# Weight layout in SBUF: high and low parts element by element in one tile instead of in tiles of their own

**Profiler page.** One profiled execution on the slowest core, in us unless ns is written; L12 is line 12 of the kernel. 1 busy time (PEld: TensorE's weight loads), 2 busy tenths in 40 slices (PEclk: granted clock), 3 DMA queues, 4 the chain that ended last, 5 costly groups with the idle time before them and its releaser, 6 DMA issues.

```text
span 1117.4 us, 24067 instructions
## 1 busy us (share of the span) xinstructions
PE 1112.0 (100%) x9732; PEld 1014.9 (91%) x9732; DVE 899.8 (81%) x966; ACT 633.1 (57%) x688; POOL 40.4 (4%) x39
## 2 busy tenths in 40 slices
PE   9999999999999999999999999999999999999998
PEld 8999999999999999999999999999999999999997
DVE  8897888878888787887878878788787887876776
ACT  7765655555555555555555555465555655546544
POOL 5332000000000000000000000000000000000000
PEclk9999999999999999999999999999999999999999
DMA  4310010100101001010010100001000010000000
GB/s 179 108 55 1 1 34 0 33 0 0 33 0 33 0 0 33 0 33 0 0 33 0 33 0 4 29 0 33 0 27 6 0 33 0 10 5 11 6 2 29
DMA packets 10664, 22.48 MB, mean 20 GB/s; under 512 B 1424, under 2 KB 1424, under 8 KB 10640
## 3 DMA queue, kind: packets, MB, share of 16 engines
q1 hardware_dynamic: 10496, 22.12, 6.0%
q10 hardware_dynamic: 144, 0.01, 0.0%
HBM read 15.83 MB, written 6.29 MB: 20 GB/s over the span
## 4 chain that ended last, share of the span: by engine, by line
PE 99%; DMA 0%; ACT 0%; issue 0%; DVE 0%
PE h_ps L753 31%; PE acc_a L767 31%; PE acc_b L775 21%; PE h_ps L760 16%; PE h_ps L788 0%; PE h_ps L929 0%; DMA taps<-tap_w 0%; PE acc_a L929 0%; PE acc_a L848 0%; PE acc_a L822 0%; PE acc_b L830 0%; PE acc_b L842 0%; PE acc_a L823 0%; PE acc_b L824 0%; PE acc_a L829 0%; ACT out_a L477 0%
## 5 line engine op out<-in xcount | busy, mean ns | idle before, releaser
L358 ACT CAST g_hi<-hidden 128x1024 fp32r<-128x1024 f32 x254 | 267.3, 1052 | 351.0 <-DVE hidden L589 238.0
L610 DVE TENSOR_TENSOR g_lo<-hidden,g_hi 128x1024 fp32r<-128x1024 f32 x254 | 310.8, 1224 | 126.5 <-ACT g_hi L358 126.4
L753 PE MATMUL h_ps<-in_hi_a,win_hi_a 64*128 64x512 f32 x1012 | 390.8, 386 | 0.0
L767 PE MATMUL acc_a<-g_hi,wout_hi_a 64*128 64x512 f32 x1012 | 390.8, 386 | 0.0
L767 PE MATMUL acc_a<-g_hi,wout_lo_a 64*128 64x512 f32 x1012 | 390.8, 386 | 0.0
L753 PE MATMUL h_ps<-in_hi_a,win_lo_a 64*128 64x512 f32 x1012 | 390.8, 386 | 0.0
L753 PE MATMUL h_ps<-in_lo_a,win_hi_a 64*128 64x512 f32 x1012 | 390.7, 386 | 0.0
L775 PE MATMUL acc_b<-g_hi,wout_b 64*128 64x512 f32 x1012 | 350.4, 386 | 0.0
L767 PE MATMUL acc_a<-g_lo,wout_hi_a 64*128 64x512 f32 x1012 | 310.1, 386 | 0.0
L775 PE MATMUL acc_b<-g_lo,wout_b 64*128 64x512 f32 x1012 | 310.1, 386 | 0.0
L584 DVE SCALAR_TENSOR_TENSOR hidden<-hidden,h_ps 128x1024 f32<-128x1024 f32 x126 | 153.8, 1221 | 59.9 <-ACT hidden L348 59.7
(11 more groups left out here) (119 smaller groups left out, 1216.7 us busy)
## 6 DMA issues: line engine op xcount, KB each, us to landing
xwin_a<-x_win SPq DMA_DIRECT2D x16, 259.0 KB, 2.7
raw_in<-w_in SPq DMA_DIRECT2D x8, 512.0 KB, 3.7
out_t<-out_a SPq DMA_DIRECT2D x16, 256.0 KB, 2.9
xwin_b<-x_win SPq DMA_DIRECT2D x15, 259.0 KB, 3.0
raw_out<-w_out SPq DMA_DIRECT2D x8, 384.0 KB, 3.6
out_t<-out_b SPq DMA_DIRECT2D x16, 128.0 KB, 2.3
xnext_b<-x_win SPq DMA_DIRECT2D x1, 259.0 KB, 4.2
taps<-tap_w ACTq DMA_DIRECT2D x1, 7.0 KB, 2.7
```

Source lines behind the costliest of these rows:

```text
L358: nc.scalar.copy(g_hi[:, g % PARTS, :], hidden[:, g % 2, :]).then_inc(hi_ready, 1)
L610: nc.vector.tensor_tensor(g_lo[:, g % PARTS, :], hidden[:, g % 2, :], g_hi[:, g % PARTS, :].bitcast(F32), ALU.subtract).then_inc(lo_ready, 1)
L753: return nc.tensor.matmul(bank(g, c), w[HALVES[r], columns(g, c)], x[HALVES[r], :], start=start, stop=c == 0 and r == 1 and term == 2)
L767: return nc.tensor.matmul(acc_a[acc][:, :], w[HALVES[r], g * CPG + c, :], x[HALVES[r], g % PARTS, c * TOK:(c + 1) * TOK], start=g == 0 and ...
```

**Old kernel.**

- median of 3 runs: 1120.0 us
- lowest run: 1119.5 us
- span of the profiled execution: 1117.4 us
- PE (matmuls) busy: 1112.0 us, 9732 of them
- PEld (weight loads) busy: 1014.9 us, 9732 of them
- VectorE busy: 899.8 us
- ScalarE busy: 633.1 us
- GpSimd busy: 40.4 us, all before 112 us
- granted TensorE clock: 1.00 in every stretch of the span

**Computes.**

```python
def _attn_ref(x, weight):
    ...
    x_unf = x_pad[:, idx, :].reshape(B, S, K, H, group)
    out = np.einsum('hk,bskhg->bshg', w, x_unf)
    return out.reshape(B, S, D).astype(np.float32)

def _moe_ref(x, w_in, w_out):
    h = x @ w_in
    relu6 = np.clip(h + 3.0, 0.0, 6.0)
    g = h * relu6 / 6.0
    return (g @ w_out).astype(np.float32)

def _moe2_ref(x, w_in, w_out):
    h = x @ w_in
    alpha = 1.0
    g = np.where(h > 0.0, h, alpha * (np.exp(np.minimum(h, 0.0)) - 1.0))
    return (g @ w_out).astype(np.float32)
```

**Modification.** Eight weight tiles (high and low parts of w_in's first 128 rows, "a", and of its doubled last 64 rows, "b", for each of the two networks) and four w_out tiles become five tiles. For the first network the two parts of w_in a alternate element by element (a step of 8 bytes from column to column), while w_in b and w_out keep each part contiguous, both in one tile. For the second network all four parts of w_in alternate (a step of 16 bytes), and the two parts of w_out a alternate (8 bytes). `wout_b` is as before. Every matmul, wait, semaphore and copy has the same operands and order; only the addresses differ, in the weight loads of TensorE and in what ScalarE and GpSimd write when they split the weights.

```diff
--- before.py
+++ after.py
@@ -80,12 +80,11 @@
         three = sb("three", [P, 1])
         sb("filler", [P, 320])
 
-        win_hi_a = [sb(f"win_hi_a{m}", [P, FF], F32R) for m in range(2)]
-        win_lo_a = [sb(f"win_lo_a{m}", [P, FF], F32R) for m in range(2)]
-        win_hi_b = [sb(f"win_hi_b{m}", [P, FF], F32R) for m in range(2)]
-        win_lo_b = [sb(f"win_lo_b{m}", [P, FF], F32R) for m in range(2)]
-        wout_hi_a = [sb(f"wout_hi_a{m}", [P, CHUNKS, DA], F32R) for m in range(2)]
-        wout_lo_a = [sb(f"wout_lo_a{m}", [P, CHUNKS, DA], F32R) for m in range(2)]
+        win_a0 = sb("win_a0", [P, FF, 2], F32R)
+        win_b0 = sb("win_b0", [P, 2, FF], F32R)
+        wout_a0 = sb("wout_a0", [P, 2, CHUNKS, DA], F32R)
+        win1 = sb("win1", [P, FF, 4], F32R)
+        wout_a1 = sb("wout_a1", [P, CHUNKS, DA, 2], F32R)
         wout_b = [sb(f"wout_b{m}", [P, CHUNKS, 2 * DB], F32R) for m in range(2)]
 
         raw_in = [sb(f"raw_in{s}", [P, 2, CPP * P]) for s in range(STAGES)]
@@ -210,11 +209,27 @@
             m, kind, k, s = piece(n)
             if kind == 0:
                 c = slice(k * CPP * P, (k + 1) * CPP * P)
-                return [(raw_in[s][:, 0, :], win_hi_a[m][:, c], win_lo_a[m][:, c]),
-                        (raw_in[s][:, 1, :], win_hi_b[m][:, c], win_lo_b[m][:, c])]
+                return [(raw_in[s][:, 0, :], in_columns(m, 0, 0, ALL, c), in_columns(m, 0, 1, ALL, c)),
+                        (raw_in[s][:, 1, :], in_columns(m, 1, 0, ALL, c), in_columns(m, 1, 1, ALL, c))]
             c = slice(k * CPP, (k + 1) * CPP)
-            return [(raw_out[s][:, :, 0:DA], wout_hi_a[m][:, c, :], wout_lo_a[m][:, c, :]),
+            return [(raw_out[s][:, :, 0:DA], out_columns(m, 0, ALL, c), out_columns(m, 1, ALL, c)),
                     (raw_out[s][:, :, DA:D], wout_b[m][:, c, 0:DB], wout_b[m][:, c, DB:2 * DB])]
+
+        ALL = slice(0, P)
+
+        def in_columns(m, rest, low, rows, c):
+
+            if m == 1:
+                return win1[rows, c, 2 * rest + low]
+            if rest:
+                return win_b0[rows, low, c]
+            return win_a0[rows, c, low]
+
+        def out_columns(m, low, rows, f):
+
+            if m == 0:
+                return wout_a0[rows, low, f, :]
+            return wout_a1[rows, f, :, low]
 
         block = ctx.enter_context(nc.Block())
 
@@ -748,23 +763,20 @@
 
             def in_a(m, g, src, c, term, r, start=False):
 
-                w = (win_hi_a, win_lo_a, win_hi_a)[term][m]
                 x = (in_hi_a, in_hi_a, in_lo_a)[term][src]
-                return nc.tensor.matmul(bank(g, c), w[HALVES[r], columns(g, c)], x[HALVES[r], :],
+                return nc.tensor.matmul(bank(g, c), in_columns(m, 0, term % 2, HALVES[r], columns(g, c)), x[HALVES[r], :],
                                         start=start, stop=c == 0 and r == 1 and term == 2)
 
             def in_rest(m, g, src, term, r, start=False, stop=False):
 
-                w = (win_hi_b, win_lo_b, win_hi_b)[term][m]
                 x = (in_hi_b, in_hi_b, in_lo_b)[term][src]
-                return nc.tensor.matmul(bank(g, r), w[HALVES[r], columns(g, r)], x[HALVES[r], :],
+                return nc.tensor.matmul(bank(g, r), in_columns(m, 1, term % 2, HALVES[r], columns(g, r)), x[HALVES[r], :],
                                         start=start, stop=stop)
 
             def out_a_part(m, g, acc, c, term, r):
 
-                w = (wout_hi_a, wout_lo_a, wout_hi_a)[term][m]
                 x = (g_hi, g_hi, g_lo)[term]
-                return nc.tensor.matmul(acc_a[acc][:, :], w[HALVES[r], g * CPG + c, :],
+                return nc.tensor.matmul(acc_a[acc][:, :], out_columns(m, term % 2, HALVES[r], g * CPG + c),
                                         x[HALVES[r], g % PARTS, c * TOK:(c + 1) * TOK],
                                         start=g == 0 and c == 0 and term == 0 and r == 1,
                                         stop=g == GROUPS - 1 and c == 1 and term == 2 and r == 0)
@@ -780,12 +792,12 @@
             def in_whole(g, c, start=False, stop=False):
 
 
-                for n, (w, x) in enumerate([(win_hi_a, in_hi_a), (win_lo_a, in_hi_a), (win_hi_a, in_lo_a)]):
+                for n, x in enumerate((in_hi_a, in_hi_a, in_lo_a)):
                     if n == 1:
                         split(pe, g // 2, 0)
                     if n == 2 and g == 0:
                         pe.wait_ge(in1_ready, 2)
-                    mm = nc.tensor.matmul(bank(g, c), w[0][:, columns(g, c)], x[1][:, :],
+                    mm = nc.tensor.matmul(bank(g, c), in_columns(0, 0, n % 2, ALL, columns(g, c)), x[1][:, :],
                                           start=start and n == 0, stop=stop and n == 2)
                 return mm
 
...
```

More of the change, by code:

```diff
@@ L821, in second_product @@
                     x = g_hi[:, g % PARTS, c * TOK:(c + 1) * TOK]
-                    nc.tensor.matmul(acc_a[acc][:, :], wout_hi_a[m][:, f, :], x, start=False, stop=False)
-                    nc.tensor.matmul(acc_a[acc][:, :], wout_lo_a[m][:, f, :], x, start=False, stop=False)
+                    nc.tensor.matmul(acc_a[acc][:, :], out_columns(m, 0, ALL, f), x, start=False, stop=False)
+                    nc.tensor.matmul(acc_a[acc][:, :], out_columns(m, 1, ALL, f), x, start=False, stop=False)
                     nc.tensor.matmul(acc_b[acc][:, :], wout_b[m][:, f, :], x, start=False, stop=False)
@@ L835, in last_product @@
                 pe.wait_ge(hi_ready, base + g + 1)
-                nc.tensor.matmul(acc_a[acc][:, :], wout_hi_a[m][:, g * CPG, :], g_hi[:, g % PARTS, 0:TOK],
+                nc.tensor.matmul(acc_a[acc][:, :], out_columns(m, 0, ALL, g * CPG), g_hi[:, g % PARTS, 0:TOK],
                                  start=False, stop=False)
@@ L845, in last_product @@
                 mm.then_inc(last_b, 1)
-                for w, x in ((wout_hi_a, g_hi), (wout_lo_a, g_hi), (wout_hi_a, g_lo)):
-                    for c in range(1 if w is wout_hi_a and x is g_hi else 0, CPG):
-                        mm = nc.tensor.matmul(acc_a[acc][:, :], w[m][:, g * CPG + c, :],
+                for low, x in ((0, g_hi), (1, g_hi), (0, g_lo)):
+                    for c in range(1 if low == 0 and x is g_hi else 0, CPG):
+                        mm = nc.tensor.matmul(acc_a[acc][:, :], out_columns(m, low, ALL, g * CPG + c),
                                               x[:, g % PARTS, c * TOK:(c + 1) * TOK], start=False,
```

**Effect.** Slower: a run takes 2.1% more time than it did.

The changed kernel takes 1143.04 us (median of 4 runs, 1142.81 to 1143.63) against 1119.75 us of before (median of 4 runs; the page before had three of them): ratio 1.0211, 95% interval 1.0199 to 1.0224, so 23 to 24 us slower. The ratio leaves out the one slow run of before, 2920.57 us.

A forecast was written before the change was run, and what follows sets the result against it. The prediction took TensorE's matmul pace, nearly set by weight loads, to bound the kernel; 1120 plus 0, less a microsecond or two for reads with less interference, gave 1118 us, range 1080 to 1165.

The forecast's parts named there:

- TensorE bounds the kernel, and only the pace counts: Whole kernel: TensorE busy 1112.0 of 1117.4 us, so only its matmul pace matters, one pair per 0.23 us.
- Writing the split weights: GpSimd over the first tiles: writing with the new steps costs 0 to 2 us, as it is busy only 40.4 us.
- The likeliest case: Weight loads: one column per step whatever the step, pace stays 0.23 us, 1118 us; within 2% given 0.52.
- The slack beside the loads: Matmul pairs: half-width pace still 0.21 us against 0.23, so loads nearly set it, leaving some 0.02 us a pair.
- The rival for slower: Second network's w_in loads: 16-byte step doubles column cost, 2304 slots add about 210 us, 1330 us; slower by over 2%: 0.25.
- the term behind it: Pace at slots with second network's w_in loads: 0.21 us plus 0.11 us for doubled column cost, 0.32 us a pair.

**Why the prediction was wrong.**

**The main cause.** The step between the columns that a weight load reads costs the 23 us. With all weights contiguous in the same five tiles the kernel took 1119.4 us against 1119.4 of before, with the second network's w_in alone at a step of 16 bytes 1134.8 against 1119.4, with the two steps of 8 bytes alone 1132.1 against 1119.6, and with the whole change 1143.0 against 1119.8. Matmuls of 512 moving columns follow each other on their row half by 227 ns with contiguous loads, by 233 ns with loads of step 8 and by 235 ns with loads of step 16. For the step of 16 bytes one reason is shown: with the matmuls cut to half their width, contiguous loads follow each other every 120 ns and those of step 16 every 233 ns, 1.8 ns a column, and a stream of 227 ns is just too short to hide that. How much of the full-width cost this limit makes isn't shown, since the step of 8 bytes reaches the same 233 ns without it.

**TensorE bounds the kernel, and only the pace counts: right but for a microsecond.** PE's busy time took 23.1 of the 23.6 us that the profiled span grew by (1112.0 to 1135.1, and 1117.4 to 1141.0). By the distances between starts, 22.0 us are a slower pace and 1.3 us are pauses.

**Writing the split weights costs 0 to 2 us: the size was right.** GpSimd went from 40.4 to 42.6 us busy. It wasn't off the path everywhere: between 86 and 110 us a VectorE instruction of 0.69 us took 2.05, 1.23 and 1.23 us beside instructions of GpSimd that split weights and had started first, and TensorE lost 1.3 us in its calls there. In the kernel before, and in those that had only a part of the steps or none, that VectorE instruction never took over 0.70 us; why the two meet in the whole change isn't shown.

**The likeliest case, that a load reads a column at the same speed whatever the step, so that the time stays: wrong, and this is the step that failed.** The forecast was 1118 us, a microsecond or two faster. The same load takes 184 ns contiguous, 190 ns at 8 bytes and 307 ns at 16 bytes, and every kernel with a step over 4 bytes was slower, by 8 to 23 us. The Trainium skill, "SBUF — State Buffer", section "Door 1: The DMA port swizzle (why `[64,N]` ≈ `[32,N]`)", says that SBUF is read in lines of 16 bytes and that two hits or more in a line are needed for full bandwidth. The trace agrees for the step of 16 bytes, one column to a line, with its spacing of 233 against at most 120 ns. For the step of 8 bytes, two columns to a line, it agrees at half width only (119.9 against 119.6 ns); at full width the pace is 233 instead of 227 ns, and there the measurement decides.

**The slack beside the loads was put at 0.02 us: wrong, by a factor of five or more.** It was read from matmuls of the convolution, 256 columns wide, which follow each other by 0.21 us; streaming was ruled out, and the 0.21 us were taken as the loads' own pace. But the convolution's operands are float32 tiles where the networks' are fp32r tiles; the profile writes both as f32. The trace has two records, each with a load, for every float32 matmul of the program (28 for 7 taps on two row halves), so one such matmul takes 0.43 us. And their pace goes with the moving width: in the kernel's first 4 us, where these records take twice as long as later, those of 256 columns stand 427 ns apart and those of 128 columns 213 ns apart, with loads of 338 ns in both. So it was streaming after all. The networks' matmuls, cut to the same 256 columns, follow each other by 0.12 us with loads of the same length, in one trace less than a microsecond after the convolution's, at the same granted clock of 1.00. So the slack is at least 227 - 120 = 107 ns, and the length of a contiguous load could grow by that much before it held the next one up.

**The rival for slower, 1330 us: the load's cost was right, its effect wrong.** It said that a step of 16 bytes doubles the column cost and adds 107 ns to a load. The load grew by 307 - 184 = 123 ns and the spacing that it needs by 233 - 120 = 113 ns or more, about as sized. What failed is the term behind it, 0.21 + 0.11 = 0.32 us: with the real 0.12 us it is 0.12 + 0.11 = 0.23 us, and against a stream of 0.227 us that leaves some 6 to 8 ns where 90 were priced. In calls with the second network's w_in alone at that step the pace of a pair went from 226.7 to 232.6 ns, 14.4 us over 128 calls of 19 pairs. The measured 1143 us lies inside the stated range of 1080 to 1165 us, but no case that was worked out gives it.

**What no step foresaw: a step of 8 bytes costs as well.** With the second network's w_in at a step of 8 bytes, and all else contiguous, the kernel took 1127.9 us against 1119.6. The pace in the row half of such a load is 233 ns against 227, though by the above its load has over 100 ns of slack, and at half the moving width the cost is gone. So it isn't a load too long to hide; it is something that happens only beside the longer stream. That the load's reads and the stream's reads of the same partitions disturb each other would fit, but no run separates this from other reasons, and it stays open.

**The parts don't add up.** 15.4 us for the step of 16 bytes and 12.6 us for the two steps of 8 make 28 us, and the change costs 23 to 24. Beside loads of step 16 the other row half is slowed to 230.7 ns even when its own loads are contiguous (beside loads of step 8 it stays at 227.1). So twelve loads of step 8 in the same call add nothing there, 232.6 ns a pair with and without them, where they add 2.5 ns beside loads of step 8; over 83 calls of 19 pairs that is 3.9 us. The row halves wait for each other at three places in a call, but they do so beside loads of step 8 too; what slows the other half beside a step of 16 stays open.

**What to carry to other kernels.**

The length of a weight load in the profile is not the time that it claims: loads of 188 ns followed each other every 120 ns, and loads of 326 ns every 233 ns. To learn whether loads are hidden, cut the moving width and see where the pace stops falling, and do it with matmuls of the same operand type as those in question. Keep the columns of a weight tile side by side in SBUF: here, on the same quarter of the loads, a step of 8 bytes cost 0.8% and one of 16 bytes 1.4%, with a stream of 512 columns that hid nearly all of it; at 256 columns the same step of 16 bytes nearly doubled the time from one matmul to the next, 233 ns in place of 120.

**What the runs showed of the hardware that was not expected.**

- A load of 128 columns on 64 rows: 184 ns recorded and 120 ns or less of spacing when contiguous, 190 ns and again 120 ns at a step of 8 bytes, 307 ns (326 at half width) and 233 ns at a step of 16 bytes. A matmul started 0.08 us before the recorded end of its own load.
- The step of 8 bytes slowed matmuls of 512 columns by 6 ns (227 to 233 ns) and those of 256 columns by 0.3 ns at most (119.6 to 119.9 ns). The row half beside it was slowed by a step of 16 bytes (230.7 ns) and not by one of 8 (227.1 ns).
- A matmul on float32 tiles is two records in the profile, each with a load; at 256 columns each record takes 0.21 us, so the matmul takes 0.43 us. A matmul on fp32r tiles of the same shape is one record of 0.12 us, and the profile names both f32.
- A VectorE instruction of 0.69 us took up to 2.05 us beside an instruction of GpSimd of 1.55 us.
